# Four mirrored token classes in the Fourier stage of a fused attention, gate and mixing kernel

## The chip, the cores and the metric

The kernel runs on one core of a Trainium2 chip. The metric is the device time of one execution in microseconds (us). The engines of the core are named as in the profile: PE (TensorE, with PEld for its weight loads), DVE (VectorE), ACT (ScalarE), POOL (GpSimd) and SP (SyncE, which issues all DMAs here).

## The reference

Three blocks follow each other on 8 batches of 576 tokens and 512 features, in fp32: a linear attention, a gated channel mix, and the block that is changed:

```python
x  = gated_mix(attention(q, k, v))             # [8, 576, 512]
X  = np.fft.fft(np.fft.fft(x, axis=1), axis=2)
u  = x + np.real(X)                            # the Fourier stage
un = (u - mean(u)) / sqrt(var(u) + 1e-6)       # over the features
return u + relu(un @ w_ch1) @ w_ch2            # w_ch1 [512, 2048]
```

The real part of the two transforms is a cosine table times x times a cosine table, less the same with sines. All matmuls are done in split form: each operand is a rounded part (hi, made by ScalarE) and a remainder (lo, made by VectorE or GpSimd), and one product is three matmuls (hi hi, hi lo, lo hi; the helper split3, lines 281 to 283).

## The kernel before

The program has three stages: attention and gate for all batches (x2, stored transposed in DRAM), the Fourier stage batch by batch, and the last two matmuls in blocks of 512 tokens. Each engine has its own program, written out by hand; semaphores order them, and an engine that waits holds up what is queued behind the wait. Loops over the middle batches are hardware loops.

In the Fourier stage a batch goes through these steps:

- SP loads x2T, the batch with its 512 features on four groups of 128 partitions and 576 tokens in a row (load_x2T, line 422). There is one buffer. The load of b+1 is issued in batch b once GpSimd has folded it and TensorE has turned all of it.
- Folds use the symmetry of the tables. GpSimd adds and subtracts the two halves of the tokens (fold_tokens, 1469) and the feature halves for the odd features (fold_odd, 1479); VectorE makes the even ones (fold_feat, 1132 to 1141). ScalarE rounds them (split_fold, 877 and 879), GpSimd takes the remainders (fold_split, 1484). All folds of b+1 are queued on GpSimd in the second half of batch b.
- Features: six tiles of 96 tokens, each with 6 matmuls of 128 columns and 6 of 256. ScalarE rounds a tile out of PSUM (y_hi, 938), VectorE takes the remainder (y_lo, 1324). Between the first three tiles TensorE turns x2T back to token rows (turn_x2, 684; ScalarE copies them into x2n, 933).
- Tokens: six groups of 96 rows, each with 9 matmuls of 258 columns (cosine, P) and 9 of 256 (sine, Q): 108 a batch. VectorE adds x, P and Q in six operations (make_u, 1268 to 1278), all with one operand in PSUM, into one of two buffers, and SP stores it (store_u, 465).

In batches 0 and 7 chunks of w_ch1 and w_ch2 are loaded, rounded (362) and split (371) on the side, and in batch 7 the norm of the first block is prepared (norm, turn, turn_lo). In the first stage, sq_lo (1160) is VectorE's remainder ahead of each down projection, and x2T of batch 0 is loaded and folded there already.

Of the kernel before, what the change touches and what calls it, by code (L numbers as in the profile page):

```python
# [32 lines left out]
def build(nc, q, k, v, mu_k, mu_r, w_k, w_v, w_r, w_ch1, w_ch2, ident_in, dft_even, dft_odd, dft_seq, x2_dram, u_dram, out):  # L33
# [15 lines left out]
    COS0, COSN = D // 4 - 1, D // 2 + 2  # L49
# [62 lines left out]
    even_hi, even_lo = (sb(two, f"even_{x}", [P, 2, D // 4], F32R) for x in ("hi", "lo"))  # L112
    odd_hi, odd_lo = (sb(two, f"odd_{x}", [P, 2, D // 2], F32R) for x in ("hi", "lo"))
    seq_hi, seq_lo = (sb(two, f"seq_{x}", [TOK, 2, 2, JT, HALF], F32R) for x in ("hi", "lo"))
    x2T = sb(two, "x2T", [P, NC, S])
    fold1 = sb(two, "fold1", [P, 2, NC, HALF])
    fold2 = sb(two, "fold2", [P, 2, 2, 2, HALF])
    fold_even = sb(two, "fold_even", [P, 2, HALF])
    x2n = sb(two, "x2n", [TOK, NT, D])
    ub = sb(two, "ub", [TOK, 2, D])  # L120
    fold_hi, fold_lo = (sb(two, f"fold_{x}", [P, 2, 2, 2, HALF], F32R) for x in ("hi", "lo"))
    y_hi, y_lo = (sb(two, f"y_{x}", [TOK, NT, D], F32R) for x in ("hi", "lo"))
# [6 lines left out]
    tables_end = sb(root, "tables_end", [P, 2 * (3 * D // 2 + 4 * JT * HALF) - 2 * NM * D])  # L129
    un = sb(root, "un", [P, NJ, D])  # L130
    unT_hi, unT_lo = (sb(root, f"unT_{x}", [P, NC, BLK], F32R) for x in ("hi", "lo"))
# [17 lines left out]
    chunks.append((dft_even.rearrange("(c p) n -> p c n", p=P), even_hi[:], even_lo[:]))  # L149
    chunks.append((dft_odd.rearrange("(c p) n -> p c n", p=P), odd_hi[:], odd_lo[:]))  # L150
    for a in range(2):
        for g in range(2):
            for t in range(JT):
                chunks.append((dft_seq[a, g, t * TOK:(t + 1) * TOK, :], seq_hi[:, a, g, t], seq_lo[:, a, g, t]))
# [56 lines left out]
    turned, turn_free = sem("turned"), sem("turn_free")  # L211
    sum_done, diff2_done, even_done = sem("sum_done"), sem("diff2_done"), sem("even_done")
    odd_ready, fold2_ready = sem("odd_ready"), sem("fold2_ready")
    fold_hi_done, fold_lo_done = sem("fold_hi_done"), sem("fold_lo_done")
    y_full, y_hi_done, y_lo_done = sem("y_full"), sem("y_hi_done"), sem("y_lo_done")
    pq_full = sem("pq_full")
    u_sum = sem("u_sum")
    u_ready = sem("u_ready")
    u_stored = [sem(f"u_stored{i}") for i in range(2)]
# [81 lines left out]
    def chunk_pair(first, x):  # L301
        steps = (3, 4, 5, 6, 7) if first else (3, 4, 5, 6, 10)
# [11 lines left out]
    def turns(b, i):  # L314
        i -= isinstance(b, int) and b == 0
        return range(2 * i, 2 * i + 2) if 0 <= i < JT else range(0)

    def by_columns(y):
        return y.rearrange("p (h two i) -> p h two i", h=2, two=2)

    def in_order(y):
        return y.rearrange("p (h i two) -> p h two i", h=2, two=2)[:, :, ::-1, :]
# [41 lines left out]
    def chunk_lo(n):  # L364
        src, raw, hi, lo = chunk_cols(n)
        e = nc.gpsimd if n % 2 else nc.vector
# [10 lines left out]
    def _(sp):  # L377
# [43 lines left out]
        def load_x2T(b):  # L421
            sp.dma_start(x2T[:], x2_dram[b]).then_inc(x2T_in, DMA)

        def batch(b, load):
# [5 lines left out]
            if isinstance(b, int) and b == B - 1:  # L430
                for n in range(V_READY, V_READY + NF + 1):
                    chunk_load(sp, n)
                wait_full(sp, use(b - 1, "xT", 7))
                for s in range(2):
                    sp.wait_ge(x2_stored[s], DMA * 4)
                load_x2T(0)
# [24 lines left out]
        def store_u(b, g, j):  # L461
            n = NT * b + (JT * g + j)
            slot = (JT * g + j) % 2
            sp.wait_ge(u_ready, n + 1)
            sp.dma_start(u_dram[bass.ds(b * S, S), :].rearrange("(n g) d -> g n d", g=2)[g, j * TOK:(j + 1) * TOK, :],
                         ub[:, slot]).then_inc(u_stored[slot], DMA)
# [4 lines left out]
        def fourier(b, first, last):  # L471
            if last:
                for n in range(DFT_READY + 10, W1_READY):
# [6 lines left out]
            if last:  # L480
                sp.wait_ge(turned, NT * B)
                sp.wait_ge(sum_done, B)
                sp.wait_ge(diff2_done, B)
                for s in range(2):
                    sp.wait_ge(u_stored[s], DMA * 3)
                load_un(0)
# [3 lines left out]
            if last:  # L490
                for n in range(W1_READY, W1_READY + NA):
                    chunk_load(sp, n)
            for i in range(NT):
                store_u(b, i // JT, i % JT)

        fourier(0, True, False)
        with sp.Fori(1, B - 1) as b:
            fourier(b, False, False)
        fourier(B - 1, False, True)


# [8 lines left out]
        sp.wait_ge(pq_full, NT * B)  # L510
        load_ures(0)
        for s in range(2):
            sp.wait_ge(u_stored[s], DMA * 3 * B)
# [21 lines left out]
    def _(pe):  # L535
# [143 lines left out]
        def fourier(b, last):  # L679
            def turn_x2(i):  # L680
                g, j = i // JT, i % JT
                after(pe, turn_free, NT * b + (i - 1))
                for c in range(NC):
                    mm = pe.transpose(bank[4 + i % 2][0:TOK, c * P:(c + 1) * P],  # L684
                                      x2T[:, c, 2 * TOK * j + g:2 * TOK * (j + 1):2], ident[:])
                mm.then_inc(turned, 1)

            for g in range(2):
                pe.wait_ge(fold_hi_done, 4 * b + (2 * g + 2))
                pe.wait_ge(fold_lo_done, 4 * b + (2 * g + 2))  # L690
                for j in range(JT):
                    i = JT * g + j
                    after(pe, y_lo_done, NT * b + (i - 1))
                    y, tok = bank[6 + i % 2][0:TOK, :], slice(j * TOK, (j + 1) * TOK)
                    for c in range(2):
                        split3(y[:, c * P:(c + 1) * P], fold_hi[:, g, 0, c, tok], fold_lo[:, g, 0, c, tok],
                               even_hi[:, c], even_lo[:, c], True, True)
                    for c in range(2):
                        mm = split3(y[:, D // 2:D], fold_hi[:, g, 1, c, tok], fold_lo[:, g, 1, c, tok],
                                    odd_hi[:, c], odd_lo[:, c], c == 0, c == 1)  # L700
                    mm.then_inc(y_full, 1)
# [864 lines left out]
```

## Time and profile before

| what | us |
|---|---|
| median of 3 runs | 1748.48 (1746.9 to 1752.27) |
| profiled execution, its span | 1747.4 |
| TensorE busy | 1649.5 |
| VectorE, ScalarE, GpSimd busy | 820.3, 500.8, 324.8 |
| first feature matmul of batch 0 | at 717.51 |
| first matmul of the last stage | at 942.94 |

The profiled execution's own time is its span of 1747.4 us; the median of the runs shown is 1.1 us above it. Matmuls are pipelined and the ends of their records are modelled, so the start of one to the start of the next is their pace. In the timeline, a row is the start, the duration, the engine, the line and the operation, output<-input by the program's names, and in brackets the idle time of the engine just before and what ended it.

### The profile page before, as it was taken

The page shows a single profiled execution, that of the slowest core. Times are in us where ns is not written, and L with a number is a line of the kernel's source. Part 1 is how long each engine was busy: PE and PEld are TensorE (multiplying, and loading weights), DVE is VectorE, ACT ScalarE, POOL GpSimd, SP SyncE. Part 2 cuts the span into 40 slices and gives each one's busy share as a digit, 9 for nine tenths or more (in the row PEclk, how much of TensorE's full clock was granted, in tenths as well). Part 3 has the DMA queues.
Part 4 walks back from the last instruction along what each step waited for, and adds up shares of the span by engine and source line. Part 5 has one row for each costly group of instructions (what it writes and reads, how often), then busy time and mean ns, then how long its engine had stood idle before and what let it go on. Part 6 is the DMA issues. An engine that isn't in the chain of part 4 may idle for free.

```text
span 1747.4 us, 26216 instructions
## 1 busy us (share of the span) xinstructions
PE 1649.5 (94%) x9872; PEld 1481.2 (85%) x9872; DVE 820.3 (47%) x1458; ACT 500.8 (29%) x902; POOL 324.8 (19%) x157
## 2 busy tenths in 40 slices
PE   4799999999999999899989999999999999999998
PEld 3698989898989899888988888888888888888887
DVE  6867585848484844767666231312121313121311
ACT  3444444444444443432333211111111111111110
POOL 2232231313121212666562100000000000000000
PEclk9899999999999999999998999999999999999999
DMA  7531403041313002322234220202010101001000
GB/s 154 120 85 36 95 14 95 19 89 37 76 42 74 14 23 69 118 95 78 90 99 144 65 73 1 72 0 72 0 62 10 51 21 37 35 26 46 23 26 24
DMA packets 154715, 100.97 MB, mean 58 GB/s; under 512 B 118576, under 2 KB 128560, under 8 KB 153648
## 3 DMA queue, kind: packets, MB, share of 16 engines
q1 hardware_dynamic: 154672, 100.38, 20.5%
q8 instruction: 28, 0.46, 0.1%
q14 instruction: 15, 0.12, 0.0%
HBM read 72.04 MB, written 28.31 MB: 57 GB/s over the span
## 4 chain that ended last, share of the span: by engine, by line
PE 70%; DVE 13%; issue 8%; ACT 5%; DMA 2%; POOL 2%; ACTq 0%; DVEq 0%; SPq 0%; POOLq 0%
PE bank L281 22%; PE bank L283 21%; PE bank L282 21%; DVE sq_lo L1160 2%; DVE sq L1166 2%; PE bank L585 2%; DVE kmix L1110 1%; ACT kn L791 1%; DVE qmax L1036 1%; PE bank L684 1%; DVE kvn L1030 1%; ACT relu L839 1%; PE bank L574 1%; DMA x2T<-x_scratch 1%; PE bank L676 1%
## 5 line engine op out<-in xcount | busy, mean ns | idle before, releaser
L1376 DVE SCALAR_TENSOR_TENSOR h_lo<-bank,h_hi 128x512 fp32r<-128x512 f32 x144 | 99.6, 691 | 566.0 <-ACT h_hi L970 566.0
L970 ACT ACTIVATE h_hi<-bank 128x512 fp32r<-128x512 f32 x144 | 86.1, 598 | 646.0 <-PE bank L283 646.0
L281 PE MATMUL bank<-unT_hi,w_hi 128*128 128x512 f32 x576 | 225.3, 391 | 1.4 <-DVE unT_lo L1318 1.4
L283 PE MATMUL bank<-unT_hi,w_lo 128*128 128x512 f32 x576 | 224.8, 390 | 0.0
L282 PE MATMUL bank<-unT_lo,w_hi 128*128 128x512 f32 x576 | 224.8, 390 | 0.0
L281 PE MATMUL bank<-sq_hi,wv_hi 128*128 128x288 f32 x512 | 161.6, 316 | 27.6 <-DVE sq_lo L1160 25.9
L281 PE MATMUL bank<-xk_hi,wk_hi 128*128 128x288 f32 x512 | 158.2, 309 | 2.3 <-DVE sq L1166 1.4
L282 PE MATMUL bank<-xk_lo,wk_hi 128*128 128x288 f32 x512 | 153.0, 299 | 0.0
L283 PE MATMUL bank<-xk_hi,wk_lo 128*128 128x288 f32 x512 | 152.6, 298 | 0.0
L283 PE MATMUL bank<-sq_hi,wv_lo 128*128 128x288 f32 x512 | 151.9, 297 | 0.0
L282 PE MATMUL bank<-sq_lo,wv_hi 128*128 128x288 f32 x512 | 151.9, 297 | 0.0
L281 PEld LDWEIGHTS bank<-sq_hi,wv_hi 128*128 128x128 f32 x512 | 96.8, 189 | 38.9 <-DVE sq_lo L1160 36.1
L281 PEld LDWEIGHTS bank<-unT_hi,w_hi 128*128 128x128 f32 x576 | 108.6, 189 | 24.1 <-DVE unT_lo L1318 1.6
L282 PEld LDWEIGHTS bank<-unT_lo,w_hi 128*128 128x128 f32 x576 | 108.6, 189 | 22.6
L283 PEld LDWEIGHTS bank<-unT_hi,w_lo 128*128 128x128 f32 x576 | 108.5, 188 | 22.5
L1166 DVE SCALAR_TENSOR_TENSOR sq<-bank,relu 128x288 f32<-128x288 f32 x128 | 58.0, 453 | 139.0 <-ACT relu L839 138.2
L282 PE MATMUL bank<-w2b_lo,h_hi 128*128 128x512 f32 x288 | 112.2, 390 | 0.0
L283 PE MATMUL bank<-w2b_hi,h_lo 128*128 128x512 f32 x288 | 112.1, 389 | 0.0
L281 PE MATMUL bank<-w2b_hi,h_hi 128*128 128x512 f32 x288 | 112.1, 389 | 0.0
L831 ACT CAST sq_hi<-sq 128x288 fp32r<-128x288 f32 x128 | 55.4, 433 | 184.6 <-DVE sq L1166 178.0
L281 PEld LDWEIGHTS bank<-xk_hi,wk_hi 128*128 128x128 f32 x512 | 97.5, 190 | 5.1 <-DVE sq L1166 2.8
L1160 DVE TENSOR_TENSOR sq_lo<-sq,sq_hi 128x288 fp32r<-128x288 f32 x128 | 87.8, 686 | 29.7 <-ACT sq_hi L831 28.8
(173 smaller groups left out, 3743.7 us busy)
## 6 DMA issues: line engine op xcount, KB each, us to landing
kn<-in_k SPq DMA_DIRECT2D x64, 144.0 KB, 3.3
qn<-in_q SPq DMA_DIRECT2D x64, 144.0 KB, 3.4
vn<-in_v SPq DMA_DIRECT2D x64, 144.0 KB, 3.6
x_scratch<-x2o SPq DMA_DIRECT2D x64, 144.0 KB, 1.8
x2T<-x_scratch SPq DMA_DIRECT2D x8, 1152.0 KB, 5.2
u_scratch<-ub SPq DMA_DIRECT2D x48, 192.0 KB, 2.1
un<-u_scratch SPq DMA_DIRECT2D x9, 1024.0 KB, 7.8
ures<-u_scratch SPq DMA_DIRECT2D x9, 1024.0 KB, 5.8
```

The source lines that it names most:

```text
L281: nc.tensor.matmul(out_, l_hi, r_hi, start=first, stop=False)
L282: nc.tensor.matmul(out_, l_hi, r_lo, start=False, stop=False)
L283: return nc.tensor.matmul(out_, l_lo, r_hi, start=False, stop=last)
L574: mm = pe.transpose(misc(u)[:, c * TOK:(c + 1) * TOK], qn[:, t, 2 * c:2 * c + 2, :].rearrange("p h d -> p (h d)"), ident[0:TOK, 0:TOK])
L585: pe.matmul(misc(u)[:, 0:HALF], kvn[:, c], qT[:, c, h * HALF:(h + 1) * HALF], start=True, stop=True).then_inc(misc_full[u[0]], 1)
L676: mm = pe.transpose(bank[6 + j % 2][:, c * P:(c + 1) * P], un[:, j, c * P:(c + 1) * P], ident[:])
L684: mm = pe.transpose(bank[4 + i % 2][0:TOK, c * P:(c + 1) * P], x2T[:, c, 2 * TOK * j + g:2 * TOK * (j + 1):2], ident[:])
L831: act.copy(sq_hi[:, f % RING], sq[:, f % 2]).then_inc(sq_hi_done, 1)
L970: act.activation(h_hi[:, f % RING], bank[4 + f % 2][:], ACT.Relu).then_inc(h_hi_done, 1)
L1160: dve.tensor_tensor(sq_lo[:, f % RING], sq[:, f % 2], sq_hi[:, f % RING].bitcast(F32), ALU.subtract).then_inc(sq_lo_done, 1)
L1166: dve.scalar_tensor_tensor(out=sq[:, f % 2], in0=bank[4 + f % 2][:, 0:HALF], scalar=0.0, in1=relu1[:], op0=ALU.max, op1=ALU.mult).then_inc ...
L1376: dve.scalar_tensor_tensor(out=h_lo[:, f % RING], in0=bank[4 + f % 2][:], scalar=0.0, in1=h_hi[:, f % RING].bitcast(F32), op0=ALU.max, op1 ...
```

## The change

The token halves are folded once more around their middle, so that four classes of tokens (cosine and sine table, even and odd output rows) of 145 and 144 tokens result, in two tiles each of 73 or 72 tokens. The feature fold comes first and is made for all 576 tokens, then the token fold, then the classes; each of the first two has a sum on GpSimd and a difference on VectorE. Features are eight tiles with 12 matmuls of 130 columns; tokens are six groups with 6 matmuls of P and 6 of Q, all of 258 columns: 72 a batch. ScalarE copies x straight into ub, which has a slot for each of the six groups, and copies Q to SBUF; VectorE makes P-Q and P+Q (mix); add_u adds them to ub, the second one mirrored, on GpSimd for the groups 0, 1, 3 and 4 and on VectorE for 2 and 5. x2T has two buffers, the batch loop is unrolled by two for this, and the load of b+1 is issued at the head of batch b. In the first stage VectorE takes over table chunks, and GpSimd makes all folds of batch 0. Chunks of w_ch1 are moved to other steps.

```diff
-    x2T = sb(two, "x2T", [P, NC, S])
+    x2T = sb(two, "x2T", [P, 2, NC, S])
+    by_pool = [q % JT < 2 for q in range(NT)]
@@ sync, fourier @@
-            if not last:
-                sp.wait_ge(sum_done, b + 1)
-                sp.wait_ge(diff2_done, b + 1)
-                sp.wait_ge(turned, NT * b + NT)
-                load_x2T(b + 1)
+            if not last:
+                after(sp, x_full, NT * b)
+                after(sp, feat_sum, b)
+                after(sp, feat_diff, b)
+                load_x2T(b + 1, 1 - par)
...
+            for q in range(NT):
...
+                store_u(b, q)
@@ tensor, fourier @@
+            def features(i):
+                c, a = i // 2, i // 2 % 2
+                if i % 2 == 0:
+                    pe.wait_ge(g_hi_done, CLS * b + (c + 1))
+                    pe.wait_ge(g_lo_first, b + 1)
+                    if c:
+                        pe.wait_ge(g_lo_done, 3 * b + c)
...
+                if i in (2, 3):
+                    after(pe, ds_ready, NT * b)
+                elif i >= 4:
+                    pe.wait_ge(y_lo_done, TILES * b + (i - 3))
...
+                for odd in range(2):
+                    of = slice(odd * YN // 2, (odd + 1) * YN // 2)
+                    for k in range(2):
+                        mm = split3(y_bank(i)[0:rows, of], g_hi[:, 2 * odd + k, tok], g_lo[:, 2 * odd + k, tok],
+                                    feat_hi[:, a, k, of], feat_lo[:, a, k, of], k == 0, k == 1)
+            def tokens(q):
+                pe.wait_ge(y_lo_done, TILES * b + (4 if q == 0 else TILES))
...
+                if q >= 2:
+                    pe.wait_ge(ds_ready, NT * b + (q - 1))
+                for a in range(2):
+                    for t in range(2):
+                        i = 4 * g + 2 * a + t
+                        k = tile_len[i]
+                        mm = split3(bank[pq_bank(q) + a][0:TOK, 0:MN], seq_hi[0:k, 2 * g + a, t, at], seq_lo[0:k, 2 * g + a, t, at],
+                                    y_hi[0:k, i, 0:MN], y_lo[0:k, i, 0:MN], t == 0, t == 1)
+            for i in range(TILES):
+                if i >= TILES - 2:
+                    turn_x2(i - (TILES - 2))
+                features(i)
+            for q in range(NT):
+                tokens(q)
+                if q + 2 < NT:
+                    turn_x2(q + 2)
@@ scalar, fourier, behind the eight y_hi @@
+            for q in range(NT):
+                q_copy(q)
+                if q + 2 < NT:
+                    x_copy(q + 2)
+                if not last and q < CLS:
+                    split_fold(b + 1, q)
@@ vector @@
+        def fold_features(b, par):
+            dve.wait_ge(x2T_in, DMA * (b + 1))
...
+            dve.tensor_tensor(fold[:, 2:4, 0:S], x[:, 0:2], x[:, 2:4], ALU.subtract).then_inc(feat_diff, 1)
+        def fold_tokens(b):
+            dve.wait_ge(feat_sum, b + 1)
+            dve.wait_ge(feat_diff, b + 1)
+            near, far = token_halves(fold)
+            dve.tensor_tensor(ed[:, 1, :, 0:HALF], near, far, ALU.subtract).then_inc(tok_diff, 1)
+        def mix(b, q):
...
+            dve.tensor_tensor(ds[:, s, 0], bank[pq_bank(q)][0:TOK, 0:MN], qs[:, s], ALU.subtract)
+            dve.tensor_tensor(ds[:, s, 1], bank[pq_bank(q)][0:TOK, 0:MN], qs[:, s], ALU.add).then_inc(ds_ready, 1)
+        def add_u(b, q):
...
+            dve.tensor_tensor(ub[:, q, 0:at], ub[:, q, 0:at], ds[:, s, 0, 0:at], ALU.add)
+            dve.tensor_tensor(ub[:, q, at:D], ub[:, q, at:D], mirrored(ds[:, s, 1]), ALU.add).then_inc(u_added[1], 1)
+            for i in range(TILES):
+                y_rest(b, i)
+                if not last:
+                    if i == 1:
+                        fold_features(b + 1, 1 - par)
+                    if i == 3:
+                        fold_tokens(b + 1)
+                    if i in (4, 5):
+                        fold_odd(b + 1, i - 4)
+                w1_chunks(i)
+            for q in range(NT):
+                mix(b, q)
+                if not by_pool[q]:
+                    add_u(b, q)
+                if not last and 1 <= q < CLS:
+                    fold_lo(b + 1, q)
@@ gpsimd, fourier @@
+            for i in range(TILES):
+                if not last:
+                    if i == 0:
+                        fold_features(b + 1, 1 - par)
+                    if i == 3:
+                        fold_tokens(b + 1)
+                    if i == 5:
+                        fold_classes(b + 1)
+                w1_chunks(i)
+            for q in range(NT):
+                if by_pool[q]:
+                    add_u(b, q)
+                if not last and q == 0:
+                    fold_lo(b + 1, 0)
```

store_u(b, q) waits for the add of that group on its engine; add_u, fold_features, fold_tokens and fold_lo stand in the same form on GpSimd (sums of 1152 elements, even classes of 580 and 576). fold_odd makes the two odd classes on VectorE (576 elements each, the second operand read backward), fold_lo the remainders of a class, y_rest the remainder of a feature tile (260 columns out of PSUM).

## Rows read from the trace of the kernel before

**Rows 1.** The page, busy time of each engine

```profile
PE 1649.5 (94%) x9872; PEld 1481.2 (85%) x9872; DVE 820.3 (47%) x1458; ACT 500.8 (29%) x902; POOL 324.8 (19%) x157
```

**Rows 2.** Timeline of PE: first matmuls of batches 0, 1, 7, last stage

```profile
717.51 0.27 PE L281 MATMUL bank<-even_hi,fold_hi 128*96 128x128 f32 x1 [0.92 <-POOL fold_lo L1484]
...
747.06 0.23 PE L281 MATMUL bank<-even_hi,fold_hi 128*96 128x128 f32 x1
...
909.50 0.31 PE L281 MATMUL bank<-even_hi,fold_hi 128*96 128x128 f32 x1
...
942.94 0.79 PE L281 MATMUL bank<-unT_hi,w_hi 128*128 128x512 f32 x1 [1.40 <-DVE unT_lo L1318]
```

**Rows 3.** Timeline of SP: last x2 stores, one x2T load

```profile
715.93 3.22 SPq L396 DMA_DIRECT2D x_scratch<-x2o  x4
...
808.12 0.38 SPq L422 DMA_DIRECT2D x2T<-x_scratch  x1
```

**Rows 4.** Timeline of POOL, its first two folds of a batch

```profile
813.51 2.67 POOL L1469 TENSOR_TENSOR fold<-x2T 128x1152 f32<-128x1152 f32 x1 [9.58 <-DMA x2T<-x_scratch]
816.41 1.43 POOL L1479 TENSOR_TENSOR fold<-fold 128x576 f32<-128x576 f32 x1 [0.23 <-POOL fold L1469]
```

**Rows 5.** Timeline of PE, a pause between token groups

```profile
796.28 0.53 PE L281 MATMUL bank<-y_hi,seq_hi 96*96 96x258 f32 x1 [1.80 <-DVE ub L1278]
```

**Rows 6.** Windows: length, busy time (instructions) by engine, granted clock, DMA share, GB/s

```profile
796.00:798.00 2.00, 1.72 (x8) 1.72 (x9) 2.00 (x8) 0.00 (x0) 2.00 (x1) 0.53 0.33 97
...
802.00:804.00 2.00, 2.00 (x18) 1.96 (x16) 0.63 (x2) 1.21 (x3) 1.93 (x2) 0.76 0.34 98
...
946.00:948.00 2.00, 2.00 (x9) 1.60 (x8) 0.00 (x0) 0.36 (x1) 0.00 (x0) 0.92 0.71 170
```

**Rows 7.** Timeline of PE at full clock: features, transposes, tokens

```profile
803.83 0.25 PE L281 MATMUL bank<-even_hi,fold_hi 128*96 128x128 f32 x1
803.91 0.25 PE L282 MATMUL bank<-even_lo,fold_hi 128*96 128x128 f32 x1
...
806.91 1.04 PE L684 MATMUL bank<-ident,x2T 128*96 128x128 f32 x8
...
812.26 0.28 PE L281 MATMUL bank<-y_hi,seq_hi 96*96 96x258 f32 x1
812.38 0.28 PE L282 MATMUL bank<-y_lo,seq_hi 96*96 96x258 f32 x1
```

**Rows 8.** Timeline of DVE: 1152, 576 and 256 elements

```profile
654.79 1.35 DVE L1093 TENSOR_TENSOR kmix<-xT 128x1152 f32<-128x1152 f32 x1
...
769.91 0.75 DVE L1132 TENSOR_TENSOR fold_even<-fold 128x576 f32<-128x576 f32 x1
...
814.33 0.42 DVE L1268 TENSOR_TENSOR ub<-x2n,bank 96x256 f32<-96x256 f32 x1 [0.90 <-PE bank L283]
814.66 0.41 DVE L1270 TENSOR_TENSOR ub<-x2n,bank 96x256 f32<-96x256 f32 x1
```

**Rows 9.** Timeline of DVE and POOL where they overlap

```profile
702.25 2.67 POOL L1469 TENSOR_TENSOR fold<-x2T 128x1152 f32<-128x1152 f32 x1
702.70 2.54 DVE L1160 TENSOR_TENSOR sq_lo<-sq,sq_hi 128x288 fp32r<-128x288 f32 x1 [0.50 <-ACT sq_hi L831]
...
795.57 2.60 POOL L1484 TENSOR_TENSOR fold_lo<-fold,fold_hi 128x576 fp32r<-128x576 f32 x1 [1.10 <-ACT fold_hi L879]
...
796.16 0.74 DVE L1132 TENSOR_TENSOR fold_even<-fold 128x576 f32<-128x576 f32 x1
```

**Rows 10.** The page, DMA issues: count, KB each, us to landing

```profile
x_scratch<-x2o SPq DMA_DIRECT2D x64, 144.0 KB, 1.8
```

**Rows 11.** Timeline of DVE, the norm in batch 7 and its turns

```profile
932.76 0.17 DVE L1300 RECIPROCAL nrm<-nrm 128x4 f32<-128x4 f32 x1
...
934.22 1.91 DVE L1312 TENSOR_SCALAR un<-un,mv,nrm 128x512 f32<-128x512 f32 x4
...
939.55 1.27 DVE L1318 TENSOR_TENSOR unT_lo<-bank,unT_hi 128x512 fp32r<-128x512 f32 x2
```

More of the change, by code:

```diff
@@ L301, in chunk_pair @@
     def chunk_pair(first, x):
-        steps = (3, 4, 5, 6, 7) if first else (3, 4, 5, 6, 10)
+        steps = (4, 6, 8, 9, 10) if first else (1, 3, 5, 8, 10)
         if x not in steps:
@@ L944, in fourier, with x_copy @@
-            for i in range(NT):
-                if last and i == 1:
-                    roots(0)
-                if first or last:
-                    for n in chunk_pair(first, NT + i):
-                        chunk_hi(n)
-                if not last and i == 2:
-                    split_fold(b + 1)
+            def x_copy(q):
+                act.wait_ge(x_full, NT * b + (q + 1))
+                after(act, u_stored[q], DMA * b)
+                act.copy(ub[:, q], bank[4 + q % 2][0:TOK, :]).then_inc(x_copied, 1)
@@ L1351, in _ @@
[L1351 to L1354 removed]
+            if last:
+                norm(0, 3)
+                norm(0, 4)
+                turn_lo(0, range(NJ))
+        fourier(0, 0, True, False)
+        with dve.Fori(0, B // 2 - 1) as i:
+            fourier(2 * i + 1, 1, False, False)
+            fourier(2 * i + 2, 0, False, False)
+        fourier(B - 1, 1, False, True)
         def emit(n):
@@ L1389, in _ @@
         dve.wait_ge(pq_full, NT * B)
-        for s in range(2):
-            dve.wait_ge(u_stored[s], DMA * 3 * B)
+        all_stored(dve, B)
         mlp(0, True, False)
@@ L1458, in _ @@
         batch(B - 1, False)
-        for n in range(V_READY, DFT_READY):
+        for n in range(V_READY, V_READY + NF - 1):
             if n % 2:
                 chunk_lo(n)
-        def fold_tokens(b, g):
-            if g == 0:
-                pool.wait_ge(x2T_in, DMA * (b + 1))
-            after(pool, fold2_ready, 2 * b + (g - 1))
-            after(pool, odd_ready, 2 * b + (g - 1))
-            pool.tensor_tensor(fold1[:, g], x2T[:, :, 0:HALF], x2T[:, :, HALF:S],
-                               ALU.subtract if g else ALU.add).then_inc(diff2_done if g else sum_done, 1)
@@ L1486, in folds, with fold_features @@
-        def folds(b):
-            fold_tokens(b, 0)
-            fold_odd(b, 0)
-            fold_tokens(b, 1)
-            fold_split(b, 0, 1)
-            fold_split(b, 0, 0)
-            fold_odd(b, 1)
-            fold_split(b, 1, 1)
-            fold_split(b, 1, 0)
-        def fourier(b, first, last):
-            for x in range(2 * NT):
-                if not last and x == NT:
-                    folds(b + 1)
+        def fold_features(b, par):
+            pool.wait_ge(x2T_in, DMA * (b + 1))
+            after(pool, g_hi_done, CLS * b)
+            after(pool, g_lo_done, 3 * b)
+            after(pool, g_lo_first, b)
+            x = x2T[:, 1 - par]
+            pool.tensor_tensor(fold[:, 0:2, 0:S], x[:, 0:2], x[:, 2:4], ALU.add).then_inc(feat_sum, 1)
+            if isinstance(b, int) and b == 0:
+                pool.tensor_tensor(fold[:, 2:4, 0:S], x[:, 0:2], x[:, 2:4], ALU.subtract).then_inc(feat_diff, 1)
@@ new lines, in fold_lo, with add_u @@
+        def fold_lo(b, c):
+            of = slice(class_at[c], class_at[c + 1])
+            pool.wait_ge(g_hi_done, CLS * b + (c + 1))
+            pool.tensor_tensor(g_lo[:, :, of], fold[:, :, of], g_hi[:, :, of].bitcast(F32),
+                               ALU.subtract).then_inc(g_lo_done if c else g_lo_first, 1)
+        def add_u(b, q):
+            at, s = D // 2 + 1, q % 2
+            pool.wait_ge(ds_ready, NT * b + (q + 1))
+            pool.wait_ge(x_copied, NT * b + (q + 1))
+            pool.tensor_tensor(ub[:, q, 0:at], ub[:, q, 0:at], ds[:, s, 0, 0:at], ALU.add)
+            pool.tensor_tensor(ub[:, q, at:D], ub[:, q, at:D], mirrored(ds[:, s, 1]), ALU.add).then_inc(u_added[0], 1)
@@ L1500, in fourier, with w1_chunks @@
+        def fourier(b, par, first, last):
+            def w1_chunks(x):
                 if first or last:
```

477 lines of the change are left out of this document (226 added, 251 removed).

## The prediction, made before the change was run

> **What bounds the kernel now.** I read four views, in this order. The page says TensorE (PE) is busy 94% of the span [rows 1]; no more can be taken from that, since it is a mean over three stages. The timeline of TensorE gives the bounds of the stage that is changed: the first feature matmul of each batch and the first matmul of the last stage [rows 2]. The Fourier stage runs from 717.5 to 942.9 us, 225.4 us in all. Batch 0 takes 29.6 us, batches 1 to 6 together 162.4 us (27.1 each), batch 7 until the last stage starts 33.4 us. Then the stage's own waits. The load of the next batch's x2T is issued at 808.12 [rows 3], and the first fold on GpSimd (POOL) starts at 813.51 [rows 4]: 5.4 us after the issue. GpSimd then works through its folds and splits, and TensorE's next batch waits for these. So a batch is a loop: load, folds, features, and the turns of x2T, which must end before the next load may overwrite it. Last the granted clock. After a pause of TensorE of 1.80 us, ahead of 796.28, it is down at half; the slice from 802 to 804 has 0.76 on average, so half until about 803.0, 6.7 us after the restart [rows 5, 6]. At the start of the last stage it was half too, and the slice from 946 to 948 has 0.92: back at about 946.3, 3.4 us after the restart at 942.94.
>
> **What the change removes and adds.** Token matmuls fall from 108 to 72 a batch; two that follow each other start 0.12 us apart [rows 7]. That removes 36 x 0.117 = 4.2 us of TensorE a batch. Feature matmuls become 96 of 130 columns where 72 of 128 and 256 stood; none costs more than the 0.117 us of 258 columns, so at most 96 x 0.117 = 11.2 us, and I show below that their price lies beside other work. The four mirrored classes need more folds, and these are shared out anew. Every fold of the next batch now stands between work of this batch: VectorE (DVE) does its tile remainders 0 and 1, then fold_features of b+1, remainders 2 and 3, fold_tokens, remainder 4, fold_odd, 5, fold_odd, 6, 7. Token matmuls from the second group on wait for all eight remainders. So what is late in the folds is late in the tokens, which the old order did not have: there the folds stood behind the remainders and lay beside the token matmuls.
>
> **Where the load goes.** The second x2T buffer frees the load from this batch's turns, but SP issues it at the head of batch b, in its queue behind the last store of batch b-1, and that waits for the last add. F is the time at which batch b's features start, that is when the last token group of b-1 ends. Then follow the copy of Q on ScalarE (258 columns; VectorE takes 0.42 for 256, which I take), mix with two operations of 258 columns (0.33 and 0.41 = 0.75) and add_u, two more (0.75) [rows 8]; the store's issue (0.4, as the load's own 0.38); and 0.6 for hand-overs and for GpSimd's add of the group before, which is under way then. The load is issued at F + 2.9 and x2T is there at F + 8.3. If the two stores just ahead of it hold it up, it is later by up to 1.0 us (192 KB each against 1152 KB in 5.4); I take 0, since nothing else is moving. Nothing of this depends on the features: the first six tiles and a turn need at most 6 x 12 x 0.117 + 0.5 = 8.9 us, and the seventh tile waits for remainder 2, which VectorE can't start before fold_features is done.
>
> **The folds.** On GpSimd a fold of 1152 elements takes 2.67 us, one of 576 takes 1.43 [rows 4], so along the line through both one of 256 takes about 0.74. VectorE needs 1.35 us for 1152 and 0.75 for 576, each 0.08 less where the next one follows [rows 8]: 1.3 and 0.7. May they lie beside each other? The rows say no: VectorE's sq_lo of 288 elements, half as many as the 0.75 us bought, took 2.54 us from 702.70, and ended 0.32 after the GpSimd fold that had begun at 702.25; and GpSimd's split at 795.57 took 2.60 where 576 elements take 1.43, because fold_even went through from 796.16 to 796.90 [rows 9]. Both read two operands from SBUF. An operation with one operand in PSUM isn't touched: 814.33 lies under the fold of 813.51 and took 0.42. So the shared folds cost their sum. fold_features 1.3 + 2.7 = 4.0; fold_tokens, which needs both halves, 4.0; then fold_odd 0.7, GpSimd's first class 1.4 ahead of the second fold_odd, that one 0.7, and the remainders 6 and 7 with 0.75: 3.6 with hand-overs. Together 11.6 us, so the tokens go on at F + 19.9. Side by side it would be 2.7 + 0.2 + 2.7 + 0.7 + 0.35 + 0.7 + 0.75 = 8.1. GpSimd's backward reads have no row; VectorE's backward operand is no slower than its forward one (814.66 against 814.33), so I take the forward price, with half as much again for the 1.4 as upper end.
>
> **The tokens.** Five groups of 12 matmuls (7.0 us) and three turns (eight transposes take 1.04 [rows 7], so 0.5 a turn) are left: 8.5 us at full clock. Of the second half of the features, 10.0 us after F, TensorE has 24 feature and 12 token matmuls and two turns, 4.4 to 5.2 us of work (the feature matmuls at 0.08, as those of 128 columns now [rows 7], or at 0.117), and, since it stood still before, up to half of 6.7 us more: it ends between F + 14.4 and F + 18.5 and then stands for 1.4 to 5.5 us before the second group. A pause of 1.80 us cost the clock, and half rate then lasted 3.4 and 6.7 us. In the middle, 5.0, it loses 2.5. mix, add_u and fold_lo follow the tokens on VectorE at 1.4 to 2.1 us a group against TensorE's 1.9 and give nothing more. A batch is 2.9 + 5.4 + 11.6 + 8.5 + 2.5 = 30.9 us, against 27.1.
>
> **The ends.** Batch 0: its load is issued after the last x2 store has landed, 719.15 + 1.8 = 721.0 [rows 3, 10], F + 3.5; w1 chunks of 512 elements (by the same lines 0.7 on VectorE, 1.3 on GpSimd) add 2 us ahead of the tokens and 1 behind: 34.5, +4.9. Batch 7 folds nothing: VectorE, with the norm's statistics between its adds, reaches the end of the tokens at about F + 21; then mix, add_u (2.0 with the copy), the norm's short steps (932.76 to 934.22, 1.45) and its scaling 1.91 [rows 11] come ahead of the four turns, two of which lay between the tokens before. These share two banks: two rounds of transposes and copies at about 1.0 and four remainders, of which two take 1.27 [rows 11], an estimate of 4.5. In all 31, -2.4. The head: the pause of 0.92 us ahead of 717.51 goes, for the first splits are made earlier; but GpSimd alone makes all folds of batch 0 (4 x 2.67 + 4 x 1.43 = 16.4 us) beside VectorE's sq_lo and table chunks, which they block; between -1 and +5, taken as 0. Sum: 6 x 3.8 + 4.9 - 2.4 = +25.3. On the profiled span of 1747.4 that gives 1772.7; the median of the runs shown stands 1.1 above that span, so 1774.
>
> By the Trainium skill, SBUF — State Buffer, "Who interferes with whom", VectorE with two SBUF inputs and GpSimd exclude each other, and the one that starts first keeps the port for its whole instruction. This trace agrees on the exclusion, with 2.54 us; not on the order, for at 795.57 GpSimd began 0.59 us earlier and yet came second.
>
> **Rivals.** *GpSimd goes first at fold_features.* Both wake on the same load; that VectorE came first at 796.16 speaks for my order. Otherwise remainder 2 comes 2.7 us later, the rest of the features and the first token group last until F + 18 to F + 20, and TensorE doesn't stand still before the second group: the 2.5 go, 28.4 a batch, 6 x 1.3 = +7.8, with +2.4 and -2.4 at the ends 1756. The Trainium skill's rule on the port (SBUF — State Buffer, as above) would bring this about if GpSimd woke first. *The folds overlap after all.* The price is at fold_features, fold_tokens and fold_odd: 3.5 us, and TensorE's pause, so 2.5 more: 24.9 a batch, 6 x -2.2 - 1.1 - 2.4 = -17, 1732, faster. It decides below 27.1 a batch. Against it: 2.54 us. For it: the rows have no pair of 1152-element folds, and where one engine is late at the start they would miss each other. *Still slower.* The load behind the stores (+1.0), half clock for 6.7 us (+0.8), backward reads on GpSimd (+0.7), over seven batches +17: 1791. That the matmuls don't fall is no rival: the loops say 6 x 2 x 2 x 3 = 72.
>
> **How the numbers follow.** My forecast 0.50; GpSimd first 0.20; still slower 0.15; overlap 0.15. The likeliest gives 1774, by itself 1765 to 1783. The range takes in the second and third and leaves out most of the overlap: 1742 to 1790. A measurement tells 0.3%, about 5 us, from no change; the 1756 lies just above that, and half of it counts as the same: faster 0.14, same 0.11, slower 0.75.
>
> **What would show it.** In the profile after: x2T loads 30 to 31 us apart, each issued some 3 us after the first feature matmul of a batch; VectorE idle for about 5 us ahead of fold_features, released by the DMA; two long gaps of TensorE a batch, ahead of the seventh tile and of the second token group; GpSimd's folds at about 4 us each; a granted clock of 0.5 in the token groups. I am wrong if the loads are issued before the stores of the batch ahead, if fold_tokens takes 2.7 us on GpSimd beside a VectorE of 1.35, or if the clock stays at 1.00 in the tokens.

## The result and the profile after

The changed kernel takes 1849.2 us (median of 4 runs, 1847.5 to 1850.5) against 1748.5 us: 1.0572 times the time before, 95% interval 1.0557 to 1.0588. I had said 1774 us, at most 1790. The profiled execution has a span of 1848.7 us, 101.3 more than before. The bounds of the stages, read as in [rows 2]:

| us | before | forecast | after |
|---|---|---|---|
| first feature matmul of batch 0 | 717.5 | 717.5 | 718.8 |
| batch 0 | 29.6 | 34.5 | 40.4 |
| batches 1 to 6 | 162.4 | 185.2 | 228.5 |
| batch 7, until the last stage starts | 33.4 | 31 | 36.5 |
| last stage | 804.5 | 804.5 | 824.7 |

Two lines do not fit at all: the six batches, and the last stage, whose code the change doesn't touch. Windows over these two stages show both, after and then before: length, busy time and instructions of PE, PEld, DVE, ACT and POOL, granted clock, DMA share, GB/s. (The first window of before begins 1.0 us ahead of its first feature matmul.)

```profile
718.76:1024.05 305.29, 226.07 (x1554) 219.62 (x1553) 155.36 (x275) 100.21 (x214) 143.36 (x109) 0.64 0.25 81
1024.05:1848.70 824.65, 819.97 (x3584) 663.38 (x3584) 190.34 (x362) 110.48 (x196) 7.94 (x6) 1.00 0.10 35
```

```profile
716.50:942.94 226.44, 203.83 (x1650) 197.70 (x1649) 154.10 (x407) 85.68 (x152) 136.31 (x70) 0.93 0.32 101
942.94:1747.40 804.46, 799.77 (x3584) 663.32 (x3584) 191.61 (x368) 110.28 (x196) 7.75 (x6) 1.00 0.11 38
```

In the Fourier stage TensorE has fewer matmuls and is busy longer, at a mean clock of 0.64 of full speed where it was 0.93. In the last stage count and clock are alike, and yet TensorE is busy 20 us longer.

Now one batch. Its features start at 839.88, those of the next at 876.46. The timeline of SP, VectorE, GpSimd and TensorE:

```profile
843.31 0.38 SPq L449 DMA_DIRECT2D x2T<-x_scratch  x1
848.62 1.36 DVE L1272 TENSOR_TENSOR fold<-x2T 128x1152 f32<-128x1152 f32 x1 [4.74 <-DMA x2T<-x_scratch]
848.64 3.83 POOL L1513 TENSOR_TENSOR fold<-x2T 128x1152 f32<-128x1152 f32 x1 [8.44 <-DMA x2T<-x_scratch]
850.37 0.38 PE L292 MATMUL bank<-feat_hi,g_hi 128*72 128x130 f32 x1 [3.44 <-DVE y_lo L1299]
852.50 1.36 DVE L1278 TENSOR_TENSOR ed<-fold 128x1152 f32<-128x1152 f32 x1 [1.85 <-POOL fold L1513]
852.55 3.83 POOL L1521 TENSOR_TENSOR ed<-fold 128x1152 f32<-128x1152 f32 x1
856.46 1.31 POOL L1529 TENSOR_TENSOR fold<-ed 128x580 f32<-128x580 f32 x1
856.48 1.90 DVE L1285 TENSOR_TENSOR fold<-ed 128x576 f32<-128x576 f32 x1 [2.29 <-POOL ed L1521]
...
860.89 0.53 PE L292 MATMUL bank<-y_hi,seq_hi 73*96 73x258 f32 x1 [4.81 <-DVE y_lo L1299]
```

The order is the one forecast: the load lands, VectorE's fold goes through in 1.36 us, GpSimd's takes 3.83 instead of the 2.67 of [rows 4], and TensorE stands ahead of the seventh tile and ahead of token group 1, each time for VectorE's remainders. What was not forecast is what follows. The granted clock in windows of TensorE (length, busy, instructions, clock, DMA share, GB/s):

```profile
854.00:856.00 2.00, 2.00 (x19) 1.00 0.00 0
862.00:864.00 2.00, 2.00 (x11) 0.50 0.06 16
870.00:872.00 2.00, 2.00 (x12) 0.50 0.34 98
874.00:876.00 2.00, 2.00 (x11) 0.50 0.34 98
878.00:880.00 2.00, 2.00 (x20) 0.50 0.35 100
882.00:884.00 2.00, 1.95 (x27) 1.00 0.98 406
```

Token group 0 ends at full clock (19 matmuls in 2 us). After the pause of 4.81 us the other five groups stand at half, 1.2 GHz (11 in 2 us), to their end, and so do the next features until about 881. In [rows 6] half rate had ended 3.4 and 6.7 us after a pause; here TensorE works without a gap for 15.6 us and it does not end.

The last stage's slowdown is in every matmul. The group of the page for w1's low half, before and then after (count, busy us, mean ns):

```profile
L283 PE MATMUL bank<-unT_hi,w_lo 128*128 128x512 f32 x576 | 224.8, 390 | 0.0
```

```profile
L294 PE MATMUL bank<-unT_hi,w_lo 128*128 128x512 f32 x576 | 227.8, 395 | 0.0
```

From start to start they stand 0.227 us apart before and 0.233 after. Of the 3,456 matmuls of 512 columns in the stage some 3,000 carry it: 3,024 x 0.0066 us = 20.0 us. The other 432, on w2c, are hardly slower; the experiments come back to them.

### The profile page after: what moved, and what is told of

It reads as the page before. It is cut to its first block, busy times and chain, and to the rows that moved or that the text cites. A ratio compares the mean times of both kernels' runs of the same rounds, so it can differ in the third digit from the quotient of the medians.

```text
span 1848.7 us, 26192 instructions
## 1 busy us (share of the span) xinstructions
PE 1691.5 (91%) x9776; PEld 1503.2 (81%) x9776; DVE 818.6 (44%) x1317; ACT 516.1 (28%) x964; POOL 342.1 (19%) x201
## 4 chain that ended last, share of the span: by engine, by line
PE 70%; DVE 12%; issue 6%; ACT 4%; DMA 3%; POOL 3%; SPq 1%; DVEq 0%; ACTq 0%; POOLq 0%
PE bank L292 22%; PE bank L294 22%; PE bank L293 22%; DMA x2T<-x_scratch 2%; DVE sq_lo L1178 2%; DVE sq L1184 2%; PE bank L610 2%; DVE kmix L1146 1%; POOL ed L1521 1%; POOL fold L1513 1%; ACT kn L827 1%; DVE qmax L1072 1%; PE bank L711 1%; PE bank L701 1%; DVE kvn L1066 1%
## 5 line engine op out<-in xcount | busy, mean ns | idle before, releaser
L292 PE MATMUL bank<-y_hi,seq_hi 73*96 73x258 f32 (+1 forms) x192 | 80.5, 420 | 37.1 <-DVE y_lo L1299 31.9
```

Of the source, the lines that this page charges most:

```text
L292: nc.tensor.matmul(out_, l_hi, r_hi, start=first, stop=False)
```

## The experiments

Three questions: what slows the last stage, what holds the clock at half, and what the late load and the shared folds cost. All times below are medians, but for the runs of only h moved, of 128 and of 64 bytes and of rows alone, which were timed once; the kernel before took 1748.2 to 1750.4 us beside them.

**Where the tiles lie.** With x2T doubled and the tables cut to other sizes, un, unT, w2c and h come to lie elsewhere in a partition. From w1_hi to unT_hi there were 123,904 bytes (two w1 tiles of 32,768, two of w2a of 8,192, then w2b with 32,768 and 1,024 and 8,192 for tables_end and un), 484 x 256. Now there are 127,104 (3,200 and 1,024 of padding instead of 1,024), 496.5 x 256; from w2a_hi to h_hi it was 356 x 256 and is 368.5 x 256. The first run does this to the kernel before and nothing else:

```diff
     un = sb(root, "un", [P, NJ, D])
+    moved = sb(root, "moved", [P, 800])
```

> The kernel before with unT and all tiles behind it moved 3,200 bytes up in each partition, which is where the changed kernel has unT (unT_hi then stands 128 bytes off a multiple of 1,024 from w1_hi, as in the changed kernel; in the kernel before it stands on one). Nothing else differs. Theory (the last stage's 20 us come from where its tiles lie): the 512-column matmuls of the last stage go from a pace of 0.2267 us to about 0.2333 us, the last stage from 804.5 to about 825 us, and the whole to about 1769 us. Rival (they come from something else in the changed program): 0.2267 us and 1748 us as before.

The second undoes it in the changed kernel:

```diff
-    x2T_end = sb(root, "x2T_end", [P, NC * S - NJ * D])
+    x2T_end = sb(root, "x2T_end", [P, NC * S - NJ * D + 224])
```

> The changed kernel with unT and all tiles behind it moved 896 bytes up, so that unT_hi stands on a multiple of 1,024 bytes from w1_hi again. Nothing else differs. Theory (placement): pace 0.2267 us in the last stage, which takes about 804 us, and the whole about 1829 us. Rival (something else): 0.2333 us and 1849 us.

Measured: 1768.1 us, ratio 1.0106 (1.0086 to 1.0125), and 1829.5 us, 19.8 less than the changed kernel. Moving tiles alone makes 18.4 us in the last stage of the kernel before, of the 20.2 to be explained, and moving them back takes all of it away. Three more tell which distance counts, the first with the padding behind unT, the others with less of it ahead of unT (32 elements, which are 128 bytes, and 16 in the same place):

```diff
+    moved = sb(root, "moved", [P, 224])
     w2c_hi, w2c_lo = (sb(root, f"w2c_{x}", ...
```

```diff
-    x2T_end = sb(root, "x2T_end", [P, NC * S - NJ * D])
+    x2T_end = sb(root, "x2T_end", [P, NC * S - NJ * D + 32])
```

> The changed kernel with only w2c, h and the tiles behind them moved 896 bytes up; unT stays. Theory (each matmul's own two operands decide, so the distance between weights and moving rows): the matmuls that read unT and w1 keep the pace of 0.2333 us, those that read h and w2a or w2b go to 0.2267 us, and the time to about 1839 us. Rival (unT's place alone decides, or that of one engine's writes): all keep 0.2333 us, 1849 us, or all go to 0.2267 us, 1829 us.

> The changed kernel with unT and all tiles behind it moved 128 bytes up. unT_hi is then 256 bytes off a multiple of 1,024 from w1_hi, and as in the kernel before 128 bytes off a multiple of 256 from the partition's start. Theory A (the distance to w1 and w2a has to be a multiple of 1,024): the pace stays above 0.2267 us, about 1849 us. Theory B (what decides is whether the operands stand alike to a multiple of 256): 0.2267 us and about 1829 us.

> The changed kernel with unT and all tiles behind it moved 64 bytes up, between the place of the changed kernel (0.2333 us, 1849 us) and that 128 bytes up (0.2267 us, 1828.5 us). Theory A (the two operands have to stand alike to a multiple of 256 bytes): still above 0.2267 us, 1835 us or more. Theory B (only a place on a multiple of 256 from the partition's start costs): 0.2267 us, about 1829 us.

Measured: 1841.4, 1828.5 and 1846.6 us. In the run with only h moved, the matmuls on unT and w1 stay slow and those on h and w2b are fast:

```profile
L294 PE MATMUL bank<-unT_lo,w_hi 128*128 128x512 f32 x548 | 215.8, 394 | 0.0
L294 PE MATMUL bank<-w2b_lo,h_hi 128*128 128x512 f32 x281 | 109.7, 390 | 0.0
```

All seven placements side by side; pace is the mean distance of starts in us among matmuls on the same pair that follow each other, from 1060 to 1700 us; distances are bytes above a multiple of 256:

| kernel | w1 to unT | pace | w2a to h | pace | last stage |
|---|---|---|---|---|---|
| before | 0 | 0.227 | 0 | 0.227 | 804.5 |
| moved 896 | 0 | 0.227 | 0 | 0.227 | 802.8 |
| moved 128 | 0 | 0.227 | 0 | 0.227 | 802.8 |
| only h moved | 128 | 0.233 | 0 | 0.228 | 815.3 |
| moved 64 | 192 | 0.233 | 192 | 0.232 | 821.6 |
| changed | 128 | 0.233 | 128 | 0.233 | 824.7 |
| before, moved 3,200 | 128 | 0.233 | 128 | 0.233 | 822.9 |

So a matmul is 0.005 to 0.007 us slower where its two operands do not start alike to a multiple of 256 bytes. A multiple of 1,024 is not needed: the run moved by 128 stands 256 off one and is fast.

In all these runs w1, w2a and w2b stayed in place, so the place of unT and h by itself, and not its distance to the weights, could be what costs. The last four chunks of w2 speak against it: w2c moves with h, and the two always start alike. In the changed kernel, with the same h, the matmuls on w2c keep nearly the durations of the kernel before (390 ns) and those on w2b do not:

```profile
L293 PE MATMUL bank<-w2c_lo,h_hi 128*128 128x512 f32 x144 | 56.3, 391 | 0.0
L293 PE MATMUL bank<-w2b_lo,h_hi 128*128 128x512 f32 x288 | 113.8, 395 | 0.0
```

A block of twelve on w2c behind one on w1 begins unevenly, as the slow ones do, and stands 0.227 us from start to start in its last third; a block on w2b alternates between 0.229 and 0.238 to its end. So the distance counts.

**What holds the clock.** 73 of 128 rows were my suspicion; the pauses, longer than any before, were the rival. The changed kernel with 128 rows, zeros in the rows added:

```diff
-                        k = tile_len[i]
+                        k = P
                         mm = split3(bank[pq_bank(q) + a][0:TOK, 0:MN], seq_hi[0:k, 2 * g + a, t, at], ...
```

> The changed kernel with its token matmuls on 128 rows instead of 73 or 72: the tables seq have zeros in the rows added, and the copies of y take 128 rows, so the sums stay. The matmuls' count and columns are unchanged. Theory (matmuls on 73 of 128 rows do not bring the clock back): the granted clock rises to 1.00 inside the token groups, these take about 11 us of a period instead of 15.6, the period goes from 37 to about 32.5 us, and the time from 1849 to about 1818 us. Rival (the pauses of 3.4 and 4.8 us ahead of the token groups set the clock, whatever the rows): the groups stay at 0.50 and the time at 1849 us.

Measured: 1819.0 us, 30 less. The pause ahead of token group 1 is still there, 4.59 us; the group starts at 850.85, and the windows behind it are

```profile
850.00:852.00 2.00, 1.15 (x6) 0.78 0.00 0
852.00:854.00 2.00, 2.00 (x12) 0.50 0.07 19
854.00:856.00 2.00, 2.00 (x16) 0.87 0.27 79
856.00:858.00 2.00, 2.00 (x19) 1.00 0.34 96
```

The clock is back at about 854.5, 3.7 us after the restart, inside the token groups, and the five groups take 10.5 us (850.85 to 861.30; 10.1 to 11.2 in batches 1 to 6). The other way round, the kernel before with fewer rows:

```diff
-  seq_hi[:, 0, g, t, ...], ..., y_hi[:, JT * g + t, ...], ...
+  seq_hi[0:72, 0, g, t, ...], ..., y_hi[0:72, JT * g + t, ...], ...
```

> The kernel before with its token matmuls cut from 96 to 72 rows: they leave out the last 24 rows of each sum over tokens, nothing else. Count and columns are unchanged. Theory (few rows keep the clock low): the clock does not come back inside the token groups, their time at half speed grows by some 5 to 9 us a batch, and the whole goes from 1748 to 1790 us or more. Rival (rows do not matter): 1748 us, within 5 us.

Measured: 1761.6 us, ratio 1.0066 (1.0045 to 1.0088). The clock does what the theory says: after a pause of 1.80 us ahead of 861.01 it stays at 0.50 through the rest of the groups and returns in the features, which begin at 864.98, at about 870.5. The price was a quarter of what I expected: in that batch only the last token group lies behind the pause.

Neither run tells whether 73 rows need the pause. That takes matmuls without the kernel's waits:

```diff
+        pe.wait_ge(h_free, NH * NB)
+        for rows, hold in ((73, 0), (128, 0), (73, 1), (128, 0), (128, 2), (73, 0), (96, 3), (73, 4)):
+            run(rows, hold)
```

Each run is 160 matmuls of 258 columns; where hold isn't 0, TensorE first waits for VectorE, about 4 us.

> The kernel before with work added behind its last stage that goes to no output: runs of 160 back-to-back matmuls of TensorE with 258 columns and weights of 96 columns, as in the token groups, some 19 us each at full clock. In order: 73 rows, 128 rows, a pause of about 4 us, 73 rows, 128 rows, a pause, 128 rows, 73 rows, a pause, 96 rows, a pause, 73 rows. Theory 1 (few rows hold the clock down by themselves): the clock falls inside the first run, without a pause; behind the pauses it stays at 0.50 through the runs of 73 rows and returns in those of 96 and 128. Theory 2 (a pause takes the clock and few rows only fail to bring it back): the first run and the sixth stay at 1.00, the third and the last stay at 0.50 to their ends. Rival (rows don't matter, and what waits there are inside the token groups is what does it): after a pause the clock returns in every run after the same time, whatever the rows.

The windows of TensorE (the runs start at 1743.19, 1762.82, 1785.88, 1819.71, 1845.03, 1865.85, 1889.15 and 1915.51):

```profile
1743.00:1763.00 20.00, 20.00 (x166) 1.00 0.14 52
...
1787.00:1819.00 32.00, 32.00 (x151) 0.50 0.00 1
1820.00:1824.00 4.00, 4.00 (x20) 0.50 0.00 0
1824.00:1825.00 1.00, 1.00 (x9) 0.85 0.00 0
1825.00:1841.00 16.00, 16.00 (x135) 1.00 0.01 1
1846.00:1848.00 2.00, 2.00 (x11) 0.50 0.03 8
1848.00:1849.00 1.00, 1.00 (x9) 0.90 0.00 0
1849.00:1865.00 16.00, 16.00 (x135) 1.00 0.00 1
1866.00:1885.00 19.00, 19.00 (x160) 1.00 0.00 1
1890.00:1895.00 5.00, 5.00 (x25) 0.50 0.00 0
1895.00:1896.00 1.00, 1.00 (x7) 0.51 0.00 0
1896.00:1912.00 16.00, 15.73 (x130) 1.00 0.00 1
1917.00:1949.00 32.00, 32.00 (x151) 0.50 0.00 1
```

Theory 2, in every run. 73 rows right behind other work, the first and the sixth run, keep 1.00 to the end. 73 rows behind a pause of 3.77 us, the third and the last, fall to 0.50 within 1 us and stay there for the other 33 us, though TensorE has no gap. 128 rows are back at full clock 3.2 us after the same pause (1845.03 to 1848.2), or 4.6 us after they take over from the slow 73 rows; 96 rows 6.8 us after it (1889.15 to 1896.0).

**The load and the folds.** The load of b+2 is issued ahead of the store of group 3 of batch b:

```diff
             for q in range(NT):
+                if ahead and q == 3:
+                    sp.wait_ge(x_full, NT * (b + 1))
+                    load_x2T(b + 2, par)
                 store_u(b, q)
```

> The changed kernel with one edit: the load of x2T for batch b+2 is issued ahead of the store of token group 3 of batch b, as soon as the last turn of batch b is done, and no longer behind the stores of groups 4 and 5. Theory (the folds begin late because the load lands 8.4 to 9.4 us behind the start of the features): the folds of batches 2 to 7 begin some 2 us behind it, six periods lose about 7 us each, and the time goes from 1849 to about 1807 us. Rival (another wait is as late: the copies of y or the final sums): less than 15 us are gained.

Measured: 1805.1 us, 44 less, with periods of 30.6 us where there were 37.0. From F to token group 1 it is 15.0 us instead of 21.4; the groups behind it, still at half clock, take 15.6 as before. Then the folds of batches 1 to 7, all on VectorE (GpSimd's calls go):

```diff
+            dve.tensor_tensor(fold[:, 0:2, 0:S], x[:, 0:2], x[:, 2:4], ALU.add).then_inc(feat_sum, 1)
             dve.tensor_tensor(fold[:, 2:4, 0:S], x[:, 0:2], x[:, 2:4], ALU.subtract).then_inc(feat_diff, 1)
...
+            dve.tensor_tensor(ed[:, 0, :, 0:HALF], near, far, ALU.add).then_inc(tok_sum, 1)
             dve.tensor_tensor(ed[:, 1, :, 0:HALF], near, far, ALU.subtract).then_inc(tok_diff, 1)
...
                     if i in (4, 5):
+                        fold_even(b + 1, i - 4)
                         fold_odd(b + 1, i - 4)
```

> The changed kernel with the folds of batches 1 to 7 all on VectorE; GpSimd keeps the first batch's, the remainder of class 0 and its final sums. Theory (the two engines' folds exclude each other, so GpSimd's part adds its own length): a fold phase of 12.25 us becomes four of 1.36 and four of about 0.75 us, some 8.5 us, seven periods lose 3.8 us each, and the time goes from 1849 to about 1822 us. Rival (VectorE's longer row delays its copies of y and its sums by as much): 1845 us or more.

Measured: 1805.0 us, 44 less where 27 were expected. The folds of one batch:

```profile
866.65 1.36 DVE L1272 TENSOR_TENSOR fold<-x2T 128x1152 f32<-128x1152 f32 x1 [5.07 <-DMA x2T<-x_scratch]
867.93 1.35 DVE L1273 TENSOR_TENSOR fold<-x2T 128x1152 f32<-128x1152 f32 x1
...
869.87 1.34 DVE L1279 TENSOR_TENSOR ed<-fold 128x1152 f32<-128x1152 f32 x1
871.13 1.35 DVE L1280 TENSOR_TENSOR ed<-fold 128x1152 f32<-128x1152 f32 x1
```

The four large folds cost VectorE alone 5.4 us and the two engines together 7.8. From the first fold to token group 1 it is 9.9 us (866.65 to 876.56) instead of 12.3: 2.4 us less, not the 3.8 expected, for the remainders in between stay. The larger part of the gain is the clock, which I had left out: it is back at 874.7, the pause ahead of group 1 is only 0.46 us in the batch shown, and the groups behind it run at full clock, 9.2 us for 15.6. That is so in four of batches 1 to 6, which makes 26 of the 44 us. The last three of these periods take 28.2 us, the four before them, batch 0's with them, still 34.7.

The repairs together: rows, load and place; the same with the folds on VectorE; then, with the diff below, the classes moved behind the remainders and the last pair of w2 chunks of batch 7 split behind group 5; and that with 73 rows again.

```diff
-                    if i in (4, 5):
-                        fold_even(b + 1, i - 4)
-                        fold_odd(b + 1, i - 4)
+            if not last:
+                fold_even(b + 1, 0)
             for q in range(NT):
                 mix(b, q)
+                if not last and q == 0:
+                    fold_even(b + 1, 1)
+                if not last and q in (1, 2):
+                    fold_odd(b + 1, q - 1)
...
-        steps = (4, 6, 8, 9, 10) if first else (1, 3, 5, 8, 10)
+        steps = (4, 6, 8, 9, 10) if first else (1, 3, 5, 8, 13)
```

> The changed kernel with three edits together: 128 rows in the token matmuls, the early load of x2T, and unT and the tiles behind it moved 896 bytes. Theory (three causes that add up): 1849 less about 30, 42 and 20 us, which is 1757 us, and down to 1739 us if the shorter pauses spare more of the clock: a period of 24 to 27 us. Rival (they overlap, because the pause and the clock it costs are one cause): 1775 us or more.

> The three edits of the run before and all folds of batches 1 to 7 on VectorE. Theory (the folds, 12.25 us with the exclusion and 8.5 us without, still end last): some 20 to 27 us below that run, about 1720 us. Rival (VectorE is now the bound, with about 20.5 us of work a batch, or the pauses are already covered): within 8 us of that run.

> The run with all folds on VectorE, the early load, 128 rows and moved tiles, and two edits more: the four class folds of VectorE go behind its eight copies of y, one ahead of each of the first sums, and the last pair of w2 chunks is split behind token group 5 of batch 7 and no longer behind group 2. Theory (token group 1 still waits 2.7 us for y, and ScalarE 4.9 us for the chunk): the wait shrinks to under 1 us, with it goes the half clock behind it, each of seven periods loses 2 to 3 us and batch 7 about 5 us, and the time goes from 1739 to about 1715 us. Rival (VectorE, with about 20.5 us of work a batch, is the bound, and what is moved is late elsewhere): above 1732 us.

> The run before with its token matmuls back on 73 and 72 rows; all else as there. Theory (rows matter only after a pause that costs the clock): where the pauses are gone the clock stays at 1.00 and the time is within 6 us of that run; each batch that still has such a pause loses up to 7 us. Rival (73 rows lose the clock by themselves, without a pause): the clock falls in the token groups of every batch, and the run is 20 us or more above the other.

| | us | ratio to before, 95% interval | mean period, batches 1 to 6 |
|---|---|---|---|
| 128 rows, early load, moved | 1764.1 | 1.0092 (1.0074 to 1.0111) | 27.3 |
| and folds on VectorE | 1739.0 | 0.9946 (0.9931 to 0.9961) | 24.0 |
| and classes and chunks moved | 1734.4 | 0.9918 (0.9901 to 0.9935) | 23.7 |
| the same with 73 rows | 1735.2 | 0.9928 (0.9910 to 0.9947) | 23.5 |

The first is 9 us above what the three gains measured alone give as a sum (30.2, 44.1 and 19.8 off 1849.2 make 1755.1); they overlap a little. The folds give 25 us, within the 20 to 27 expected, though from that higher start they do not reach the 1720. With every repair the change is worth 14 us, 0.8%. The last edit is mostly a miss: batch 7 falls from 35.5 to 30.9 us, but the periods hardly move. Nor do the rows matter any more, though with 73 it is at half for some 6 us around the end of most batches. One period of the run with 73 rows and one of that with 128 tell why (columns as in the first windows):

```profile
849.97:873.65 23.68, 21.15 (x193) 20.34 (x193) 20.27 (x35) 11.30 (x24) 8.55 (x10) 0.86 0.33 108
```

```profile
849.62:872.18 22.56, 18.48 (x194) 17.67 (x193) 20.23 (x35) 11.33 (x24) 8.61 (x10) 1.00 0.35 113
```

VectorE works 20.2 us in either, and of the 4.1 us that TensorE stands still in the second window VectorE ends 4.0. The last run takes 1.65 us of it away, in the kernel with 128 rows:

```diff
-    by_pool = [q % JT < 2 for q in range(NT)]
+    by_pool = [True] * NT
```

> The fastest kernel so far (1734 us) with one edit: the final sums of token groups 2 and 5 go from VectorE to GpSimd, which then has all six. Theory (VectorE, with some 20 us of work in a period of 23.3 us, is the bound): 1.65 us of its work leave each of eight periods, and the time goes to about 1722 us. Rival (GpSimd's sums, at 1.37 us each and excluded by VectorE's folds, now end last): 1732 us or more.

Measured: 1750.0 us, 16 more. GpSimd's sums end late, SP's store of group 2 waits for them, and the load of x2T behind it in the queue is issued at 857.42, 0.4 us after the features began (at 857.04), so VectorE waits for it again:

```profile
864.50 1.36 DVE L1273 TENSOR_TENSOR fold<-x2T 128x1152 f32<-128x1152 f32 x1 [4.83 <-DMA x2T<-x_scratch]
```

Only batch 1, whose load had been issued 5.4 us ahead of its features, shows what the edit was for: 20.6 us where that kernel took 22.4. That VectorE bounds the other batches stays argued.

## Why the prediction was wrong

The direction and the loop were right, the price was not. On the span the forecast was 1772.7 us, 76.0 too low. By its own steps:

- **The load, x2T, the folds: held, each a little short.** In the batch shown F to the load is 3.43 us (forecast 2.9), the load to the first fold 5.31 (5.4), the first fold to token group 1 12.27 (11.6). Over batches 2 to 6 F to token group 1 is 21.4 us on average for the 19.9, and so 7.6 us of the error: 0.3 a batch ahead of the load, 0.5 in it (5.3 to 6.3 us), 0.7 in the folds. Two stores of 192 KB at the rate that I used would have been up to 1.8 us, not the 1.0 that I named; how much of the 0.5 they are, no run shows. The exclusion is there in every pair, and VectorE's order too: at 848.62 and 852.50 VectorE starts 0.02 and 0.05 us ahead and keeps its 1.36 us, at 856.46 GpSimd starts 0.02 ahead and VectorE takes 1.90 for 0.75. The Trainium skill, SBUF — State Buffer, "Who interferes with whom", says the one that starts first keeps the port; these three pairs, and the same three in each of batches 1 to 6, agree, unlike the one from which I had doubted it.
- **The clock term, "it loses 2.5": this step failed.** With 8.5 us of tokens it made 11.0 us; each of batches 1 to 6 has 15.6, so 7.1 us are lost. That is 4.6 us above the forecast, 27.4 in six batches. I had taken the return of the clock from [rows 6] as a time after a pause, whatever follows it. But both times it returned under matmuls on 128 rows: in the last stage, and behind 796.28 in the features, which begin 2.7 us before 803.0:

```profile
800.25 0.31 PE L281 MATMUL bank<-even_hi,fold_hi 128*96 128x128 f32 x1
```

73 rows don't bring it back (third run of the rows alone), and so each period waits for the next features. With 128 rows the five groups take 10.1 to 11.2 us, about my 11.0. In batch 0, at half from 737.8 to 761.7, they take 15.9 us for the 12.0 in my sum, another 3.9; with 128 rows still 14.2, so the rows are less than half of this one, and the rest stays open.
- **The last stage, counted as 0: failed.** +20.2 us; moving tiles alone makes 18.4 in the kernel before and undoes all of it in the changed one. I had read "code unchanged" as "time unchanged" and had not looked where the larger buffer pushes unT and h.
- **Batch 1, 28.0 us from F to token group 1 for the 19.9: 8.1.** I had counted the w1 chunks on VectorE and GpSimd, but not in SP's queue: six chunk loads stand ahead of x2T's, which is issued 6.2 us behind F and ends 9.4 us later (folds at 774.80). With the early load batch 1 takes 30.6 us.
- **Batch 7, 5.5 us above.** ScalarE waits 4.55 us for a chunk of w2 that SP queues behind two stores; splitting that pair later gave 4.6 us back.
- **The head, and batch 0 up to its token group 1**: 1.3 us, counted as 0, and 24.5 us for the 22.5 in my sum, 2.0. What makes these no run shows.

These make 7.6 + 27.4 + 3.9 + 20.2 + 8.1 + 5.5 + 1.3 + 2.0 = 76.0 us. Of the rivals, the folds never overlapped and GpSimd never went first at fold_features. "Still slower" had the direction and, with its half clock, the right term, but at 0.8 us a batch instead of 4.6.

## What to carry to other kernels

When a change enlarges a buffer, look where everything behind it in the partition lands: here TensorE's two operands had to start alike to a multiple of 256 bytes, or matmuls far away in the program paid, 20 us in all. When it makes matmuls shorter in rows, ask what will bring the clock back after the next pause; that TensorE works without a gap was not enough here (73 rows, 33 us at 0.50). And price a load by what stands ahead of it in its queue, not by when its buffer is free.

## What the runs showed of the hardware that was not expected

- A run of 73 of 128 rows without a gap kept the clock it started with: 1.00 for 19.6 us behind full work, 0.50 for 33 us behind a pause of 3.77 us. With 96 rows the clock came back after 6.8 us, with 128 after 3.2 us.
- Matmuls of 512 columns at full clock: 0.227 us from start to start where weights and moving rows start alike to a multiple of 256 bytes, 0.233 where they start 128 or 192 bytes off that. The Trainium skill, TensorE: Matmul & The Clock Gate, "Step-by-step: what each phase is for", says that loading the next weights takes nothing from the running matmul's reads of SBUF. These runs show that the places of the two do matter to each other; whether the reads meet there, no run shows.
